# Building the state's k rows from transposes of the grown k, in a kernel of linear attention and two expert layers

### What does this kernel compute?

```python
f = 1 / (1 + exp(-f_logit))                       # B=2, H=8, S=768, D=48
for t in range(S):
    state = f[:, :, t, :, None] * state + einsum('bhd,bhe->bhde', k[:, :, t], v[:, :, t])
    y[:, :, t] = einsum('bhd,bhde->bhe', q[:, :, t], state)
x = y.transpose(0, 2, 1, 3).reshape(1536, 384)
h = x @ w_in                                      # 384 -> 2048
x = (h * tanh(softplus(h))) @ w_out               # 2048 -> 384
e = argmax(x @ w_gate)                            # 8 experts, the best one alone
out = prob[e] * (relu(x @ w1[e]) @ w2[e])         # 384 -> 1024 -> 384
```

### Which lines change?

k in token rows is no longer loaded and multiplied by the exponential of its own sum. A new step `turn` transposes the grown k (`kd`, 4 pieces of 128x128) on PE, and ACT copies the result from PSUM to `kh`. What is then missing, the decay over the whole chunk, is put on the state after the new product has been added: (old + product) * decay in place of old * decay + product. Chunks 5 and 11, which hand no state on, get no `turn`, and no sum after each token either. The sum in token rows, its exponential and the load of k in token rows stay in the general way alone. In the opening, `turn` stands between `scores` and the next chunk's `pre`; later it stands right behind `y` of the chunk before; `turn` and `state` of chunk 3 move from the end of the opening into the first steps of the stream.

```diff
@@ first_schedule
     for T in range(TG):
-        out.append(("scores", T))
+        out += [("scores", T), ("turn", T)]
         if T + 1 < TG:
             out += [("pre", T + 1), ("grow", T + 1), ("mix", T + 1)]
         out += [("gate", FIRST + T), ("state", T, 0), ("y", T), ("x", T)]
...
-    return out + [("flag", 1), ("pre", TG), ("mix", TG), ("ahead", 1), ("state", TG, 0)]
+    return out + [("flag", 1), ("pre", TG), ("mix", TG), ("ahead", 1)]
@@ body_schedule
             if part == 0 and T + 1 < NT:
                 out += [("pre", T + 1), ("grow", T + 1), ("mix", T + 1)]
+            if part == 0 and T == TG:
+                out += [("turn", T), ("state", T, 0)]
             elif part == 1:
                 out.append(("scores", T))
             elif part == 2:
                 out += [("y", T), ("x", T)]
+                if T + 1 < NT:
+                    out.append(("turn", T + 1))
             elif part == 3 and T + 1 < NT:
                 out.append(("state", T + 1, places))
@@ buffers and loads
-        qkk = sb("qkk", [P, 2, QKK])
+        qk = sb("qk", [P, 2, QK])
-        kh = sb("kh", [P, 2, NLW])
+        kh = sb("kh", [P, 2, KW])
+        kk = sb("kk", [P, DM])
-                sp.dma_start(qkk[:, T % 2], qkk_in[:, T]).then_inc(s_q[T % 2], 16)
+                sp.dma_start(qk[:, T % 2], qk_in[:, T]).then_inc(s_q[T % 2], 16)
@@ gpsimd
-            nc.gpsimd.memset(kh[:, :, DM:NLW], 0.0).then_inc(s_pad, 1)
+            nc.gpsimd.memset(kh[:], 0.0).then_inc(s_pad, 1)
@@ scalar
-            def mix(T):
-                _, after = pre_bank(T)
-                act.wait_ge(s_Ls, T + 1)
-                nc.scalar.activation(kh[:, T % 2, 0:DM], after[:, 0:DM], ACT.Exp, scale=-1.0
-                                     ).then_inc(s_PS, 1)
+            def turn(T, unsafe, base):
+                _, bank_ = pre_bank(T)
+                if T % C == C - 1:
+                    return
+                if not unsafe:
+                    act.wait_ge(s_kt, updates(T) + 1)
+                    nc.scalar.copy(kh[:, T % 2], bank_[:, 0:KW]).then_inc(s_kh, 1)
+                    return
...
@@ vector, mix
-                dve.wait_ge(s_PS, T + 1)
-                vec.tensor_tensor(kh[:, T % 2, 0:DM], kh[:, T % 2, 0:DM], kk(T), ALU.mult).then_inc(s_kh, 1)
@@ vector, state
+                if T:
+                    dve.wait_ge(s_y, T)
+                dve.wait_ge(s_pc, T + 1)
                 if T % C == 0:
...
-                    vec.tensor_copy(st[:, T % 2], s_heads).then_inc(s_st, 1)
+                        vec.tensor_tensor(new, s_heads, decay, ALU.mult).then_inc(s_st, 1)
                     return
...
-                vec.tensor_tensor(st[:, T % 2], st[:, (T + 1) % 2], decay, ALU.mult).then_inc(s_stt, 1)
-                dve.wait_ge(s_stt, n - T // C)
-                dve.wait_ge(s_S, n + 1)
-                vec.tensor_tensor(st[:, T % 2], st[:, T % 2], s_heads, ALU.add).then_inc(s_st, 1)
+                    dve.wait_ge(s_S, n + 1)
+                    vec.tensor_tensor(new, old, s_heads, ALU.add).then_inc(s_stt, 1)
+                dve.wait_ge(s_stt, n - T // C)
...
+                    vec.tensor_tensor(new, new, decay, ALU.mult).then_inc(s_st, 1)
@@ tensor, sums_read
-                pe.wait_ge(s_PS, chunks)
+                pe.wait_ge(s_pc, chunks)
@@ tensor, pre
-                mm(after[:, 0:DM], c_("after"), nl[:, T, 0:DM], start=True, stop=True).then_inc(s_Ls, 1)
+
+            def turn(T, unsafe):
+                _, bank_ = pre_bank(T)
+                if T % C == C - 1:
+                    return
...
+                pe.wait_ge(s_kd, T + 1)
+                for a in range(PAIRS):
+                    last = nc.tensor.transpose(bank_[:, a * P:(a + 1) * P], kd[:, T % 2, a], ident)
+                last.then_inc(s_kt, 1)
@@ tensor, state
-                pe.wait_ge(s_kh, T + 1)
+                pe.wait_ge(s_kh, updates(T) + 1)
-                    last = mm(s_heads[rows_of(h), h // 2], kh[:, T % 2, h * D:h * D + DP], vt[:, T % 2, h],
+                    last = mm(s_heads[rows_of(h), h // 2], kh[:, T % 2, h * DP:(h + 1) * DP], vt[:, T % 2, h],
```

More of the change, by code:

```diff
@@ L33 @@
 EP = 32
-QKK = 2 * PAIRS * P + DM
+QK = 2 * PAIRS * P
+KW = H * DP
 GR = 4
@@ L198, in tail_schedule, with build @@
     return out
-def build(nc, f_in, qkk_in, v_in, w_in, w_out, w_out_t, w_gate, w1, w2, consts, out):
+def build(nc, f_in, qk_in, k_in, v_in, w_in, w_out, w_out_t, w_gate, w1, w2, consts, out):
     ctx = ExitStack()
@@ L376, in build @@
         s_mx, s_mt, s_m1, s_flag = sem("total_max"), sem("total_max_row"), sem("total_max_one"), sem("flag_ready")
-        s_L, s_Ls = sem("prefix_sum"), sem("suffix_sum")
+        s_L, s_Ls, s_kk = sem("prefix_sum"), sem("suffix_sum"), sem("k_rows_in")
         s_P, s_PN, s_PS = sem("prefix_decay"), sem("prefix_growth"), sem("suffix_decay")
-        s_qd, s_kd, s_kh = sem("q_decayed"), sem("k_grown"), sem("k_decayed")
+        s_qd, s_kd, s_kh = sem("q_decayed"), sem("k_grown"), sem("k_rows_ready")
+        s_kt = sem("k_grown_transposed")
         s_sc0 = sem("scores_done")
@@ L424, in qT @@
         def qT(T):
-            return qkk[:, T % 2, 0:PAIRS * P].rearrange("p (a t) -> p a t", a=PAIRS)
+            return qk[:, T % 2, 0:PAIRS * P].rearrange("p (a t) -> p a t", a=PAIRS)
         def kT(T):
-            return qkk[:, T % 2, PAIRS * P:2 * PAIRS * P].rearrange("p (a t) -> p a t", a=PAIRS)
-        def kk(T):
-            return qkk[:, T % 2, 2 * PAIRS * P:QKK]
+            return qk[:, T % 2, PAIRS * P:2 * PAIRS * P].rearrange("p (a t) -> p a t", a=PAIRS)
         def logs(T, h):
@@ L441, in half, with heads @@
             return slice(DP * (h % 2), DP * (h % 2) + D)
+        def heads(x):
+            return x.rearrange("p (h d) -> p h d", h=H)[:, :, 0:D]
         def over_gate(w):
@@ L660, in pre @@
                 nc.scalar.activation(pc[:, T * PAIRS:(T + 1) * PAIRS], ends, ACT.Exp, scale=-1.0).then_inc(s_pc, 1)
-            def mix(T):
-                _, after = pre_bank(T)
-                act.wait_ge(s_Ls, T + 1)
-                nc.scalar.activation(kh[:, T % 2, 0:DM], after[:, 0:DM], ACT.Exp, scale=-1.0
-                                     ).then_inc(s_PS, 1)
+            def turn(T, unsafe, base):
[6 more added lines that the diff above has]
+                    return
+                act.wait_ge(s_kh, updates(T))
+                act.dma_start(kk[:], k_in[:, T]).then_inc(s_kk, 16)
+                act.wait_ge(s_Ls, updates(T) - updates(base) + 1)
+                nc.scalar.activation(heads(kh[:, T % 2]), bank_[:, 0:DM].rearrange("p (h d) -> p h d", h=H), ACT.Exp,
+                                     scale=-1.0).then_inc(s_PS, 1)
             def grow(T):
@@ L787, in run @@
                         grow(item[1])
-                    elif item[0] == "mix":
-                        mix(item[1])
+                    elif item[0] == "turn":
+                        turn(item[1], unsafe, base)
                     elif item[0] == "scores" and unsafe:
@@ L901, in mix, with turn @@
                 vec.tensor_tensor(qd[:, T % 2], qd[:, T % 2], qT(T), ALU.mult).then_inc(s_qd, 1)
-                dve.wait_ge(s_PS, T + 1)
-                vec.tensor_tensor(kh[:, T % 2, 0:DM], kh[:, T % 2, 0:DM], kk(T), ALU.mult).then_inc(s_kh, 1)
+            def turn(T, base):
+                if T % C == C - 1:
+                    return
+                dve.wait_ge(s_kk, 16 * (updates(T) - updates(base) + 1))
+                dve.wait_ge(s_PS, updates(T) - updates(base) + 1)
+                vec.tensor_tensor(heads(kh[:, T % 2]), heads(kh[:, T % 2]), kk[:].rearrange("p (h d) -> p h d", h=H),
+                                  ALU.mult).then_inc(s_kh, 1)
             def grow(T):
@@ L960, in general, with state @@
                 dve.wait_ge(s_am, T + 1)
-            def state(T):
+            def state(T, unsafe):
                 if T % C == C - 1:
@@ L965, in state @@
                 n = updates(T)
+                decay = pc[:, T * PAIRS:(T + 1) * PAIRS].unsqueeze(2).to_broadcast([P, PAIRS, PW])
+                new, old = st[:, T % 2], st[:, (T + 1) % 2]
+                if T:
+                    dve.wait_ge(s_y, T)
+                dve.wait_ge(s_pc, T + 1)
                 if T % C == 0:
-                    if T:
-                        dve.wait_ge(s_y, T)
                     dve.wait_ge(s_S, n + 1)
-                    vec.tensor_copy(st[:, T % 2], s_heads).then_inc(s_st, 1)
+                    if unsafe:
+                        vec.tensor_copy(new, s_heads).then_inc(s_st, 1)
+                    else:
+                        vec.tensor_tensor(new, s_heads, decay, ALU.mult).then_inc(s_st, 1)
                     return
-                dve.wait_ge(s_pc, T + 1)
                 dve.wait_ge(s_st, n)
-                decay = pc[:, T * PAIRS:(T + 1) * PAIRS].unsqueeze(2).to_broadcast([P, PAIRS, PW])
-                dve.wait_ge(s_y, T)
```

(38 more changed lines are left out.)

### What did one profiled run look like?

The page is one execution under the profiler, slowest core; times in us unless marked ns, Lnnn a source line. Parts: engine busy times, 40 slices in busy tenths (PEclk is TensorE's granted clock), DMA queues, the critical chain, the costliest instruction groups (busy, mean ns, idle before and its releaser), DMA issues.

```text
span 457.8 us, 8912 instructions
## 1 busy us (share of the span) xinstructions
PE 426.9 (93%) x3443; PEld 397.6 (87%) x3443; DVE 332.1 (73%) x658; ACT 243.0 (53%) x484; POOL 128.3 (28%) x105
## 2 busy tenths in 40 slices
PE   2498799999999999999999999999999999999993
PEld 1366488999989899989999999988799999999993
DVE  2576789887887666778656788869577887887851
ACT  4174567766654646555556567647173473473340
POOL 0520232324223524233533347315012102102101
PEclk9799999999999999999999999999999999999997
DMA  8999883730032230030143002301848568568401
GB/s 295 408 362 392 314 259 108 245 99 2 1 99 78 76 99 0 1 100 2 53 160 117 1 8 81 138 0 42 292 122 310 163 210 310 151 210 309 159 16 35
DMA packets 30085, 66.67 MB, mean 146 GB/s; under 512 B 2117, under 2 KB 20701, under 8 KB 29649
## 3 DMA queue, kind: packets, MB, share of 16 engines
q1 hardware_dynamic: 23760, 51.77, 33.5%
q10 hardware_dynamic: 4480, 9.49, 5.5%
q0 software_dynamic: 1792, 4.73, 2.7%
HBM read 54.15 MB, written 12.62 MB: 146 GB/s over the span
## 4 chain that ended last, share of the span: by engine, by line
PE 88%; DVE 5%; issue 3%; ACT 2%; DMA 1%; SPq 0%; ACTq 0%; POOL 0%; POOLq 0%; DVEq 0%
PE acc L1493 22%; PE bank L1476 21%; PE bank L1602 6%; PE acc L1602 6%; PE bank L1524 6%; PE bankA L1524 6%; PE bankA L1453 3%; PE bankA L1391 3%; PE bankA L1373 2%; PE bankA L1476 2%; PE bankA L1375 1%; PE bank L1533 1%; DMA nl<-in_f_logit 1%; PE bank L1427 1%; PE acc L1505 1%
## 5 line engine op out<-in xcount | busy, mean ns | idle before, releaser
L570 POOL TENSOR_SCALAR mu<-mu 128x384 f32<-128x384 f32 x64 | 79.7, 1246 | 175.4 <-ACT mu L714 175.3
L1011 DVE TENSOR_TENSOR g_raw<-mh,ml 128x384 f32<-128x384 f32 x64 | 35.9, 561 | 48.0 <-ACT ml L722 47.6
L1116 DVE TENSOR_TENSOR w_lo<-stage,w_hi 128x768 fp32r<-128x768 f32 x64 | 59.8, 955 | 9.1 <-ACT w_hi L731 9.1
L1493 PE MATMUL acc<-w_out_hi,g_hi 128*128 128x392 f32 x192 | 65.5, 341 | 0.3 <-ACT lg L812 0.3
L1493 PE MATMUL acc<-w_out_hi,g_lo 128*128 128x392 f32 x192 | 65.2, 340 | 0.0
L1493 PE MATMUL acc<-w_out_lo,g_hi 128*128 128x392 f32 x192 | 65.2, 340 | 0.0
L1476 PE MATMUL bank<-xT_hi,w_in_hi 128*128 128x384 f32 x177 | 64.5, 365 | 0.3 <-DVE xT_lo L985 0.2
L1476 PE MATMUL bank<-xT_lo,w_in_hi 128*128 128x384 f32 x177 | 59.5, 336 | 0.0
L1476 PE MATMUL bank<-xT_hi,w_in_lo 128*128 128x384 f32 x177 | 59.4, 336 | 0.0
L724 ACT ACTIVATE g_hi<-g_raw 128x384 fp32r<-128x384 f32 x64 | 33.6, 525 | 44.9 <-DVE g_raw L1011 44.9
L714 ACT ACTIVATE mu<-bank 128x384 f32<-128x384 f32 x59 | 28.9, 490 | 46.2 <-PE bank L1476 46.2
(11 more groups left out here) (209 smaller groups left out, 1024.9 us busy)
## 6 DMA issues: line engine op xcount, KB each, us to landing
stage<-in_moe_w SPq DMA_DIRECT2D x16, 1536.0 KB, 6.9
qkk<-in_qk SPq DMA_DIRECT2D x12, 704.0 KB, 5.1
dispatched<-far SPq DMA_DIRECT2D x4, 1158.0 KB, 11.8
vt<-in_v SPq DMA_DIRECT2D x12, 384.0 KB, 4.4
xs<-dispatched SPq DMA_DIRECT2D x8, 386.0 KB, 6.3
w_in_raw<-in_moe_w_in ACTq DMA_DIRECT2D x4, 768.0 KB, 9.9
w_turned<-in_moe_w_out_turned ACTq DMA_DIRECT2D x1, 3072.0 KB, 18.0
w_out_raw<-in_moe_w_out ACTq DMA_DIRECT2D x2, 1536.0 KB, 16.9
```

The costliest lines, as they stand in the source:

```text
L570: nc.gpsimd.tensor_scalar(mu[:, n % 2], mu[:, n % 2], E20, None, ALU.min).then_inc(s_um, 1)
L1011: vec.tensor_tensor(g_raw[:, (n - 1) % GR], mh[:, (n - 1) % 2], ml[:, (n - 1) % 2], ALU.mult).then_inc(s_g, 1)
L1116: vec.tensor_tensor(lo[:, part], stage[m][:, part], hi[:, part].bitcast(FP32), ALU.subtract).then_inc(s_lo, 1)
L1493: last = mm(acc_bank[j][:, 0:WO], gT[a][:, n % GR, j * P:(j + 1) * P], w[b][:, f], start=(f == 0 and a == b), stop=(f == NF1 - 1 and a == 1))
```

### How long did it take before?

| | |
|---|---|
| median of 3 runs | 462.06 us (461.68 to 462.19) |
| the profiled execution: its own time, its span | 459.72 us, 457.8 us |
| PE busy | 426.9 us (93%) |
| DVE busy | 332.1 us (73%) |
| ACT busy | 243.0 us (53%) |
| POOL busy | 128.3 us (28%) |
| granted PE clock, mean | 0.987 of full speed |
| chain that ended last, by engine | PE 88%, DVE 5%, issue 3%, ACT 2%, DMA 1% |

### What was predicted before the run?

PE alone was taken to bound the stream from about 58 us, a relay of DVE, ACT and PE the part before. Sum: 462.06 - 1.7 (stream) - 0.4 (opening) = 460.0 us, range 457.8 to 462.4 us.

### Did it help?

The kernel now needs 0.78% less time.

| | before | after |
|---|---|---|
| median of 8 runs each | 462.47 us (461.68 to 463.53) | 458.58 us (457.36 to 461.01) |
| ratio, with its 95% interval | | 0.9922 (0.9893 to 0.995) |
| the profiled execution: its own time, its span | 459.72 us, 457.8 us | 461.01 us, 459.1 us |

The change is 3.9 us faster by the medians (462.47 - 458.58), and 3.1 us in a second batch (459.3 against 462.43 us, ratio 0.9933, 0.9904 to 0.9962). So the spans of one trace each cannot be set against each other; stretches of them can.

The account below looks back on a forecast made before the run.

Parts of the forecast that it names:

- The stream, forecast at 1.7 us: From about 58 us on, where PE sets the end alone: 5.2 us from sums removed, less 3.0 to 4.0 us for transposes.
- The step by which a removed sum of 0.84 us gives back 0.65 us: In the stream, each of 8 prepared chunks loses its 0.84 us sum but gains about 0.65 us, 5.2 us in all.
- The step on the transposes: In the stream, six chunks (4, 6 to 10) get four transposes each, 0.5 to 0.6 us, so 3.0 to 4.0 us lost.
- The opening, forecast at 0.4 us: Relay of DVE, ACT and PE: branch into the stream 1 to 2 us earlier, against added transposes and waits; uncertain by 1.5 us.
- the effect that the forecast named, DVE without the multiplication of kh: In the opening, DVE loses the multiplication of kh, 0.47 us on the chain for chunk 2 and again for chunk 4.
- The strongest way to the other side: Opening and chunk 3: PE-ACT rounds cost about 1 us four times, transposes use up the stream's gain; about 463.5 us.

### Why was the prediction right in its direction and short in its size?

The forecast was 460.0 us, a gain of 2.1 us; the medians of two batches gave 458.58 and 459.3 us, gains of 3.9 and 3.1 us. The main cause of the measured outcome is TensorE's stream: the new way for chunks 4 to 10 alone, with the opening and the loads as before, took 460.04 against 462.18 us, 2.1 us less. The rest, 1.0 to 1.8 us, comes from the opening and the first steps of the stream, and its cause is argued and not shown: TensorE's clock there, which the forecast left out, and a shorter relay speak for a gain, a stop of TensorE speaks against it.

**The stream, forecast at 1.7 us: right in its mechanism, and in its size partly by luck.** It sets the end alone there, as the chain said, and what goes from it shortens the run. From chunk 3's y to chunk 11's the traces show 172.45 us before and 170.49 us after, 1.96 us less; the kernel with the stream's change alone shows 170.49 us too. The step by which a removed sum of 0.84 us gives back 0.65 us was right: 0.84 + 1.59 us for the sum and the dense group behind it became 1.78 us. The step on the transposes was mis-sized: I counted 0.5 to 0.66 us for four of them, but the dense group behind them takes 1.57 us where it took 1.76 us behind y, so they cost 0.40 us. What a group of small matmuls costs depends on what stood there before it; I had used that for the sum and forgotten it for the transposes. Seven sums and six transposes lie in that stretch: 7 x 0.65 - 6 x 0.40 = 2.15 us, less a wait of 0.24 us ahead of chunk 5's y, is 1.9 us. I had counted eight sums (0.65 us too much, for chunk 4's stands ahead of the gate weights, where TensorE waits anyway) and 3.0 to 4.0 us for transposes that cost 2.4: the two errors nearly cancel.

**The opening, forecast at 0.4 us by adding and taking away durations: the step that failed.** It took the durations of one trace for those of every execution, and it had no term for TensorE's clock. That trace of before was one of its shortest executions (459.72 us, against a median of 462.47), and in it the clock stayed up. PE stands still for 2.7 to 3.0 us until ACT has copied the gate weights, and in three of four traces of kernels with that stretch the granted clock behind it was 0.50 to 0.68. The same matmuls then took 6.75 to 8.32 us instead of 5.86. The mean clocks of the timed runs fit: of 48 runs of before whose clock is on record, four had 0.986 or 0.987, as that first trace had (0.987), and took 459.6 to 460.3 us; the median of the other 44 is 462.4 us. With 14 unread products put into that stretch the kernel before took 460.55 us against 462.18, 1.6 us less for more work. With the products and the new way in the stream it took 457.95 us against 462.43, 4.5 us less, within the measured range of what the two give singly (2.1 and 1.6 us).

The change breaks that stretch up as well. It puts chunk 3's transposes and state product between chunk 4's sums and the products of the gate weights, and in place of one wait of 2.7 us there are two, 1.19 us ahead of the state product and 1.38 us ahead of the gate weights' transposes. The rows show the product that decides on the general way (L1657, then L1705) and the work on the gate weights, in the trace of before and then in that of after (the bracket holds the idle time before an entry and what ended it):

```profile
42.31 0.27 PE L1657 MATMUL acc<-cst,tmx 128*1 128x128 f32 x1 [0.39 <-DVE tmx L892]
48.94 2.78 PE L1677 MATMUL acc<-w_turned,w_gate_s 128*32 128x512 f32 x24
54.43 0.66 PE L1682 MATMUL acc<-cst,wog 128*128 128x128 f32 x4 [2.70 <-ACT wog L815]
```

```profile
46.28 0.27 PE L1705 MATMUL acc<-cst,tmx 128*1 128x128 f32 x1
50.31 0.66 PE L1422 MATMUL bankA<-cst,kd 128*128 128x128 f32 x4
52.16 0.88 PE L1475 MATMUL bank<-vt,kh 128*64 128x96 f32 x16 [1.19 <-issue]
52.97 2.78 PE L1727 MATMUL acc<-w_turned,w_gate_s 128*32 128x512 f32 x24
57.13 0.55 PE L1732 MATMUL acc<-cst,wog 128*128 128x128 f32 x3 [1.38 <-ACT wog L832]
```

The wait ahead of the transposes is shorter because a relay of DVE, ACT and POOL is. From the deciding product to those transposes it took 12.12 us before (42.31 to 54.43) and 10.85 us after (46.28 to 57.13), while the way to the products of the gate weights stayed the same (6.63 and 6.69 us). So the changed opening wins 1.3 us there even against an execution of before whose clock stays up; in two further traces of after, in which a lowered clock reaches into this part, it wins about 0.2 us. It fits the effect that the forecast named, DVE without the multiplication of kh: 0.47 us for each chunk, and two of them lie in this part, those of chunks 3 and 4. With chunk 4's alone gone, in the stream's change by itself, the part took 11.70 us.

In none of four traces with the changed opening is the clock lowered behind the gate weights' transposes. That the clock is what the filling won is shown by the times and traces of the kernel before; that it is also what the changed opening won is argued from its traces, since no run took that effect out of the changed kernel, or parted it from the shorter relay.

**What the opening gives back.** In all four traces with the changed opening TensorE stops for 2.5 to 2.8 us at 40 us, between two products of one group, and three of the four show the lowered clock behind it (nine products of `up` in 2.4 to 3.0 us instead of 1.76). No trace of the old opening has this stop. I forecast nothing of the kind. It costs more than the shorter relay wins: chunk 3's y ends at 62.45 to 63.00 us in the three traces of the changed kernel, and at 60.29 and 60.66 us in the two of before. It fits that the changed kernel was 1.35 us slower than the stream's change with the filled stretch (459.3 against 457.95 us). The executions of the changed kernel spread from 456.5 to 461.1 us, and only ones of 460.3 to 461.0 us were traced, so whether the short ones lack the stop, and with it where the opening's share of the gain in the medians comes from, stays open.

**The strongest way to the other side**, four rounds from PE to ACT and back of about 1 us each in the opening, came in two places: 0.72 us ahead of chunk 2's state product and 1.19 us ahead of chunk 3's. The second of them lay where PE would have stood still anyway.

### What carries over to other kernels?

Before a change is priced from one trace, hold that trace's own time against the timed runs: where it lies outside their spread, the trace may lack or have something that most executions don't, and a second trace of the stretch in question is needed. An idle stretch of TensorE (2.7 us here) costs more than its length if the clock falls behind it (6.75 to 8.32 us for work of 5.86 us here): look at the granted clock in the stretch behind, and try unread products in the gap as a test of that cost. A small group of matmuls taken out of this dense stream was worth its own time less what the group behind it lost by its new neighbour (0.65 us for a sum of 0.84 us), and the same held, with the other sign, for a group put in (0.40 us for transposes of 0.59 us).

### What was not expected of the hardware?

The stop of TensorE coincides with what looks like a late block of its program. The instruction queue q8 moved 32 packets and 0.52 MB in the run, 16 KB each. In the four traces of the changed opening the packet that comes during the stop comes 445 to 462 recorded instructions of TensorE (products and weight loads) after the one before it; in the six of the old opening there are 206 to 356 between these two packets. In the trace of after the packets of q8 are missing from 27 to 39.5 us,

```profile
## 3 DMA queue, kind: packets, MB, share of 16 engines
q10 hardware_dynamic: 1756, 3.00, 66.3%
q1 hardware_dynamic: 436, 1.32, 31.5%
```

and one comes from 39.5 to 42 us, while TensorE stands still (40.19 to 43.00 us):

```profile
q10 hardware_dynamic: 276, 0.53, 57.5%
q1 hardware_dynamic: 107, 0.44, 45.4%
q8 instruction: 1, 0.02, 2.8%
```

In the trace of before a packet of this queue comes in the stretch from 35 to 39.9 us, and TensorE does not stop. The Trainium skill says in "Runtime: NRT & Kernel Launch", Instruction fetch mechanics, that programs come in blocks of 16 KB through a DMA queue of the engine's own, with the cost mostly hidden. The size agrees with the queue's 0.52 MB in 32 packets; the hiding does not hold here, if the packet is what TensorE waits for, which only the coincidence in time says. Why the packet comes late with the changed opening is open. The crowd of other transfers is not enough of a reason: with loads and clearings moved away the stop stayed at 2.54 us, at a DMA share of 0.62 in place of 1.05.

The clock is not the same from execution to execution: behind the same idle stretch of 2.7 us it stayed at 1.00 in one trace of before and fell to 0.55 in the next. Behind a stop of 2.54 us it fell in two traces of the changed kernel and stayed up in that of the one with fewer transfers.
